# VectorE puts one operation on a pair's outputs behind each copy of a turned tile

## The edit

VectorE's function `outputs(p)` is cut into `output_step(p, x)` with x = 0 to 3. Instead of running as a whole ahead of the first copy, step x runs right behind copy x. The operations, their shapes and their semaphores are the same; for pairs 0 to 3 steps 2 and 3 are empty. No other engine's list is touched.

```diff
-            def outputs(p):
+            def output_step(p, x):
...
-                dve.wait_ge(s["out_hi"], 2 * p + 1)
-                nc.vector.tensor_tensor(xol[:, i // 2, k, b, :], early, xoh[:, i // 2, k, b, :].bitcast(F32),
-                                        ALU.subtract)
-                dve.wait_ge(s["out_hi"], 2 * p + 2)
-                if i < 2:
+                if x == 0:
+                    dve.wait_ge(s["out_hi"], 2 * p + 1)
+                    nc.vector.tensor_tensor(xol[:, i // 2, k, b, :], early, xoh[:, i // 2, k, b, :].bitcast(F32),
+                                            ALU.subtract)
+                elif x == 1 and i < 2:
+                    dve.wait_ge(s["out_hi"], 2 * p + 2)
                     nc.vector.tensor_tensor(t1, x32[:, 2, k, b, :], early, ALU.subtract).then_inc(s["out_lo"], 1)
-                    return
-                nc.vector.tensor_tensor(t2, late, t1, ALU.subtract).then_inc(s["t_sum"], 1)
-                nc.vector.tensor_tensor(xol[:, 3, k, b, :], late, xoh[:, 3, k, b, :].bitcast(F32), ALU.subtract)
-                nc.vector.tensor_tensor(t3, late, t3, ALU.subtract)
-                dve.wait_ge(s["t_sum"], p - 3)
-                nc.vector.tensor_tensor(t4, early, t2, ALU.subtract).then_inc(s["out_lo"], 1)
+                elif x == 1:
+                    dve.wait_ge(s["out_hi"], 2 * p + 2)
+                    nc.vector.tensor_tensor(t2, late, t1, ALU.subtract).then_inc(s["t_sum"], 1)
+                elif x == 2 and i >= 2:
+                    nc.vector.tensor_tensor(xol[:, 3, k, b, :], late, xoh[:, 3, k, b, :].bitcast(F32), ALU.subtract)
+                elif x == 3 and i >= 2:
+                    nc.vector.tensor_tensor(t3, late, t3, ALU.subtract)
+                    dve.wait_ge(s["t_sum"], p - 3)
+                    nc.vector.tensor_tensor(t4, early, t2, ALU.subtract).then_inc(s["out_lo"], 1)
...
             def pair(p):
-                if p >= 0:
-                    outputs(p)
                 for q in range(4):
                     if p >= 0 and p + 1 < PAIRS:
                         copy_turned(p + 1, q)
+                    if p >= 0:
+                        output_step(p, q)
                     if p + 2 < PAIRS and q < 3:
```

## What the kernel has to compute

```
attn: q, k, v (2, 8, 768, 64); scores = q k^T / 8, kept where key < 4 or 0 <= query - key < 128
      a = exp(scores - max) / (sum + 1e-9); out = a v
x    = attn out as (1536, 512)
moe:  P = exp(x w_gate - max), 8 x {P /= rows; P /= columns; P *= N/E}
      x = sum_e P[:, e] * (relu(x w1[e]) w2[e])          w1[e] 512 x 1024, w2[e] 1024 x 512
moe2: (x w_a) * (x w_b) w_out                            d_ff 1536
```

## Baseline

| | us |
|---|---|
| device time, median of 3 runs (range) | 1472.44 (1471.27 to 1473.92) |
| the profiled execution | 1470.91 |
| its span | 1469.1 |
| of it, TensorE busy | 1407.6 (96%) |
| VectorE busy | 802.6 (55%) |
| ScalarE busy | 500.4 (34%) |
| TensorE's mean granted clock | 0.983 of full |

### Its profile

The page is one execution under the profiler, slowest core; times in us unless marked ns, Lnnn a source line. Parts: engine busy times, 40 slices in busy tenths (PEclk is TensorE's granted clock), DMA queues, the critical chain, the costliest instruction groups (busy, mean ns, idle before and its releaser), DMA issues.

```text
span 1469.1 us, 20683 instructions
## 1 busy us (share of the span) xinstructions
PE 1407.6 (96%) x7384; PEld 1255.3 (85%) x7384; DVE 802.6 (55%) x1597; ACT 500.4 (34%) x1085; POOL 208.6 (14%) x284
## 2 busy tenths in 40 slices
PE   5886988999999999999999999999999999999998
PEld 4665877889988899988899988899888989999997
DVE  7886654545454444545445454444545566656664
ACT  5764222223232232322223232232322343332331
POOL 3322101101010110101101011010101321111100
PEclk9987998999999999999999999999999999999999
DMA  4221101010010100001000010100001001011002
GB/s 151 85 63 38 43 15 43 16 43 30 29 34 28 52 29 29 29 29 57 27 30 29 29 57 15 43 29 29 29 29 44 15 30 44 17 42 44 29 1 86
DMA packets 49725, 56.47 MB, mean 38 GB/s; under 512 B 2432, under 2 KB 37376, under 8 KB 49664
## 3 DMA queue, kind: packets, MB, share of 16 engines
q1 hardware_dynamic: 44768, 53.26, 11.3%
q10 hardware_dynamic: 4896, 2.41, 0.6%
HBM read 52.51 MB, written 3.15 MB: 38 GB/s over the span
## 4 chain that ended last, share of the span: by engine, by line
PE 89%; DVE 5%; ACT 3%; issue 2%; POOL 0%; DMA 0%; DVEq 0%; POOLq 0%; ACTq 0%
PE ps L601 29%; PE ps L603 29%; PE ps L602 29%; ACT pr L897 2%; PE ps L545 1%; DVE pr L1227 1%; PE ps L626 1%; PE ps L664 1%; DVE pt L1236 0%; ACT pt L906 0%; PE ps L519 0%; DVE pr L1201 0%; DVE acc L1513 0%; DVE w2l L1190 0%; DVE wsl L1190 0%
## 5 line engine op out<-in xcount | busy, mean ns | idle before, releaser
L601 PE MATMUL ps<-xoh,wsh 128*128 128x384 f32 x1232 | 414.4, 336 | 2.8 <-DVE xol L1519 2.1
L603 PE MATMUL ps<-xol,wsh 128*128 128x384 f32 x1232 | 413.2, 335 | 0.0
L602 PE MATMUL ps<-xoh,wsl 128*128 128x384 f32 x1232 | 413.0, 335 | 0.0
L601 PE MATMUL ps<-w2h,hh 128*128 128x512 f32 x912 | 361.7, 397 | 15.1 <-DVE acc L1500 10.1
L603 PE MATMUL ps<-w2l,hh 128*128 128x512 f32 x912 | 360.6, 395 | 0.0
L602 PE MATMUL ps<-w2h,hl 128*128 128x512 f32 x912 | 360.6, 395 | 0.0
L1503 DVE SCALAR_TENSOR_TENSOR acc<-ps,g_now,acc 128x512 f32<-128x512 f32 x180 | 134.9, 750 | 200.4 <-PE ps L603 200.4
L601 PEld LDWEIGHTS ps<-xoh,wsh 128*128 128x128 f32 x1232 | 231.9, 188 | 7.4 <-issue 2.3
L602 PEld LDWEIGHTS ps<-xoh,wsl 128*128 128x128 f32 x1232 | 231.8, 188 | 3.7
L603 PEld LDWEIGHTS ps<-xol,wsh 128*128 128x128 f32 x1232 | 231.8, 188 | 0.0
L601 PEld LDWEIGHTS ps<-w2h,hh 128*128 128x128 f32 x912 | 172.4, 189 | 54.2 <-DVE acc L1500 11.8
(11 more groups left out here) (140 smaller groups left out, 1334.9 us busy)
## 6 DMA issues: line engine op xcount, KB each, us to landing
raw<-in_w_dram SPq DMA_DIRECT2D x32, 512.0 KB, 3.5
raw<-in_w_dram SPq DMA_DIRECT2D x16, 1024.0 KB, 5.1
rk<-in_k_dram SPq DMA_DIRECT2D x8, 384.0 KB, 4.5
rq<-in_q_dram SPq DMA_DIRECT2D x8, 384.0 KB, 5.4
raw<-in_w_a_dram SPq DMA_DIRECT2D x6, 512.0 KB, 3.5
raw<-in_w_b_dram SPq DMA_DIRECT2D x6, 512.0 KB, 3.8
raw<-in_w_out_dram SPq DMA_DIRECT2D x6, 512.0 KB, 3.5
out_dram<-acc SPq DMA_DIRECT2D x12, 256.0 KB, 2.0
```

Source lines behind the costliest of these rows:

```text
L601: nc.tensor.matmul(o, ah, bh, start=first, stop=False, skip_group_check=True)
L602: nc.tensor.matmul(o, al, bh, start=False, stop=False, skip_group_check=True)
L603: return nc.tensor.matmul(o, ah, bl, start=False, stop=last, skip_group_check=True)
```

## Measured

Change in run time: -0.6%.

| | before | changed |
|---|---|---|
| device time, median us (runs) | 1472.72 (4: 1471.27 to 1473.92) | 1464.14 (4: 1462.41 to 1464.40) |
| profiled execution, us | 1470.91 | 1463.99 |
| its span, us | 1469.1 | 1462.2 |
| TensorE's mean granted clock | 0.983 | 0.992 |

The ratio is 0.994, with a 95% interval of 0.9922 to 0.9957: 8.6 us less, where 6.4 were forecast (1466.0, range 1462.0 to 1471.0).

The account below looks back on a forecast made before the run. The attention was taken as bound by a ring through VectorE, PE and ScalarE, not by TensorE. Gains of 1.8 + 1.74 + 1.2 + 0.7 = 5.4, plus 1.0 for pair 1's clock, make 6.4 us: median 1466.0, range 1462.0 to 1471.0.

Parts of the forecast that it names:

- pair 6: Attention stretch without masks: first copy 2.32 us earlier, `weigh` then waits for out_lo; gain 0.7 us, 2.1 at full clock.
- The ring that is entered at the first mask: Attention chain of VectorE, PE and ScalarE: moving an operation from ahead of the first mask into VectorE's gaps shortens it.
- Pairs 0 to 3: Attention: copy 0.93 us earlier, first mask 0.46; gains 0.36, 0.46, 0.36 and 0.6, sum 1.8 us, plus 1.0 by pair 1's clock.
- The operations fit into VectorE's gaps: Pair 4: four moved operations hidden in VectorE's 2.97 us of gaps but for about 0.1; first mask 1.86 earlier, gain 1.74.
- The clock in pairs 4 to 6: PE's gap ahead of the turn falls from 2.84 to about 0.5 us, but 1.6 ahead of `weigh` come; no gain taken.
- Pair 5: No split behind the fourth copy, so t3 and t4 stand in the path, less 0.3 us; gain 1.2 us.
- The added wait: PE's `weigh` waits 1.6 us for t4 (out_lo) in pair 4; hidden with 0.3 us to spare, nothing to spare in pair 5.
- Rival A: Pairs 4 to 6: late out_lo makes PE wait, its clock falls, `weigh` and next turn slow; 1478 us, chance 0.07.
- Rival B: Attention: operations only move along the ring, VectorE's gaps closing with others'; 2.7 us gain, 1469.7, chance 0.15.
- Rival C: Behind the attention: PE's 3.00 us issue wait ends at its own time, taking the gain back; 1472.4 us, chance 0.08.
- hangs on the end of `weigh`: Behind pair 7's `weigh`: PE's 3.00 us issue wait and the dense stage follow its end, so the gain passes through whole.
- Rival D: Attention: gaps ahead of the turns kept the clock low, now full in all stretches; 10.0 us less, 1462.4, chance 0.15.

Follow-up runs that it names:

- e1: Against the kernel before: only the first copy moved ahead of a pair's output operations, first mask left where it was; 1471.40 us, ratio 0.9994.
- e3: Against the kernel before: the changed order in pairs 4 to 7 alone, pairs 0 to 3 in the old order; 1466.75 us, ratio 0.9968.
- e8: Against the changed kernel: in pairs 4 to 7 t2, late xol, t3 and t4 all behind the fourth copy, so out_lo comes later; 1468.23 us.
- e5: Against the changed kernel: out_lo split in two, t4 behind the third copy with its own semaphore, late xol and t3 behind the fourth; 1462.73 us.
- e6: As the changed kernel with out_lo split in two, plus t1 behind the third copy instead of the second in pairs 0 to 3; 1462.29 us.
- e4: Against the changed kernel: first output operation (xol) ahead of the first copy, not behind it; 1464.46 us, ratio 0.9955 to the kernel before.
- e2: Against the kernel before: the changed order in pairs 0 to 3 alone, pairs 4 to 7 in the old order; 1469.41 us, ratio 0.9983.

## Looking back

### Why the prediction was right, and what was mis-sized

| stretch | forecast gain | measured, from the two traces |
|---|---|---|
| pairs 0 to 3 | 1.8, and 1.0 by the clock in pair 1 | 57.47 - 54.84 = 2.6 |
| pair 4 | 1.74 | 17.38 - 15.37 = 2.0 |
| pair 5 | 1.2 | 16.42 - 14.78 = 1.6 |
| pair 6 | 0.7 | 11.07 - 9.39 = 1.7 |
| sum | 6.4 | 8.0 |

- *The ring that is entered at the first mask* was right. e1 shows it: with the copy moved and the masks left, no gain.
- *Pairs 0 to 3* were right to 0.2 us, the wait that fell to 0.52 and the clock of pair 1 with it. In pairs 0 and 2 the 0.29 gained stand beside 0.36.
- *The operations fit into VectorE's gaps* was right. Pair 4's first mask is 1.85 us earlier (forecast 1.86), and t3 and t4 lie in the wait for the split, which is down from 0.92 to 0.60. That split comes 2.63 us earlier in its stretch.
- *The clock in pairs 4 to 6* is the step that was mis-sized: "I take no gain of the clock there". With the shorter wait the turn behind it takes 1.09 instead of 1.97 us, in pair 4 and in pair 5. e3 shows that this comes from these pairs' own order. In pair 6 it is nearly all of the miss, 1.7 instead of 0.7: the eighteen matmuls of the turns that took 4.70 us in a row take 1.09, 0.98 and 0.55, and `weigh` starts 1.9 us earlier in the stretch, near the bound of 2.1. In pair 4 the 2.0 lie between 1.74 and 2.6.
- *Pair 5* came out at 1.6 instead of 1.2 by terms that partly cancel. The fourth copy came 3.2 us earlier in its stretch and not 1.8, with the turns and scores ahead of it at full clock; t3 and t4 took the 0.93 that were counted. Then VectorE's own rows got longer: the sum of the rows takes 0.67 instead of 0.42 us and the division 3.02 instead of 2.60. The 0.3 us that I credited to the sum's wait for exp aren't borne out: ScalarE's last exp and the read-out of its sum end at 121.15 before, just ahead of the row at 121.18, and now at 114.80, 0.36 us ahead of a row that is longer still.
- *The added wait* of 1.6 us (1.89 measured) was called hidden with 0.3 us to spare in pair 4. It wasn't quite: the low clock behind it made `weigh` 1.4 us longer, and 0.54 us of that reached the ring. In pair 5, where the clock stayed up, VectorE waited for nothing.
- *Rival A* had the right mechanism and a fraction of its price. e8 moves out_lo later and takes back 2.7 us in its stretches, 5 by its median. It didn't turn the sign. (Two slips in it: 3.72 and 0.88 make 4.60 us and not 4.75, and 12 matmuls in 1.63 us aren't full speed, since the same twelve take 1.30 at a clock of 1.00.) *Rival B* is out by the masks and the gaps.
- *Rival C* is out for the time: from the end of pair 6's stretch to the end of the span it is 1330.3 to 1332.6 us in nine of the ten traces, and 1327.3 in the other. But "hangs on the end of `weigh`" isn't borne out. The issue wait was 3.00 and 2.69 us in the two first traces, 1.07 in the second trace of the same changed kernel and 0.52 in e8, where that `weigh` ran at the low clock, and 3.50 in e5. From the *start* of `weigh` to the first product it was 6.2 to 6.8 us in nine traces and 7.3 in e5: a slow `weigh` shortened this wait and delayed the product little. What ends it, no run shows.
- *Rival D*, the full clock everywhere, came within 1.7 us of the measured median; I had it at 0.15, which was low by the rows: the same argument, a long gap that goes, held for most of pairs 4 to 6, and I used it for pair 1 alone.
- The changed kernel's short pauses cost it nothing in pairs 0 to 3: with 0.52, 0.22, 0.82 and 0.56 us in pairs 1 and 2, and similar sums in 0 and 3, its clock was 1.00 there in both traces. But e1, with 0.52, 0.69 and 0.82 us in pair 1 and much the same in 2 and 3, had 0.77 to 0.89. The rule of the Trainium skill that I weighed, in "TensorE: Matmul & The Clock Gate", section "A second HAM failure mode: psum-queue depth-cycling", is borne out by the second and not by the first. My rows of pairs 0 and 2 were too thin an argument against it.

What stays open: how much of e8's 5 us by its medians is more than the spread of the runs; what ends the issue wait; and in how many runs of each order the clock falls. An order in which neither PE nor VectorE waits ahead of pairs 5 and 6 wasn't tried.

### What to carry to other kernels

Among engines that feed each other in small steps, look for the instruction at which the longest chain enters the busiest engine, and put ahead of it only what the chain needs; work for a later stage goes into that engine's waits. Freeing another engine sooner is worth nothing if the next thing that it needs comes no sooner. When a release (here out_lo) travels with the work that is put off, price the wait of the engine behind it, and with TensorE its clock: here PE's waits for a copy of 1.39 us and more had work at half clock behind them, those of 1.62 to 1.89 us ahead of `weigh` in five cases of twelve, at up to about 1 us a stretch.

### What the runs showed of the hardware that was not expected

- TensorE's clock went down behind smaller waits than I had thought. Waits for a copy of 1.39 us (e5, e6), 1.45 and 2.84 (before) had work at 1.2 GHz behind them, but 1.29 in pair 2 of e3 did not (1.00), nor did 0.95 in pair 2 of before. Ahead of `weigh`, 1.62 to 1.89 us had it five times of twelve: the same 1.89 stands ahead of slow work in pair 4 of the changed kernel and ahead of fast work in pair 5. At 0.98 both happened in one kernel: full in pair 2 of e4, low in pairs 1 and 4. And three waits of 0.52, 0.69 and 0.82 us close together stand ahead of low clock in pair 1 of e1; in its pair 0, with 0.36, 0.82 and 0.47, the clock was 1.00. So the length of one wait doesn't decide it in these traces.
- VectorE's division by the row sums (L1227, 128x272) has a median of 355 ns and a longest of 894 in the changed kernel, 698 before. The long ones lie in pair 5, where GpSimd's additions run beside more of them: the eight take 3.02 us and took 2.60. The second line is of e2, whose pair 5 is in the order of before.

```profile
116.08 3.02 DVE L1227 TENSOR_SCALAR pr<-pr,esum 128x272 f32<-128x272 f32 x8
```

```profile
120.04 3.01 DVE L1227 TENSOR_SCALAR pr<-pr,esum 128x272 f32<-128x272 f32 x8
```

GpSimd's four additions (L430 to L435, 0.72 to 0.74 us each) run in the changed kernel from 114.27 to 117.31, beside the division for 1.23 us. Over all ten traces the division goes with this overlap and not with the order: 1.22 to 1.24 us of it and 3.01 to 3.02 us in five (both of the changed kernel, e2, e3, e4), 0.53 to 0.55 and 2.58 to 2.60 in four (before, e1, e5, e8), 0.36 and 2.43 in e6. That costs 0.4 us of pair 5's gain. That the one engine holds up the other is argued from this; no run moves the additions away.
- The same program's profiled span was 1462.2 us once and 1457.0 the other time, of which only 0.6 lies ahead of the first product behind the attention (132.89 and 132.30). The last of the copies at L1504 begins at 223.55 and 220.07: 2.9 of the 5.2 us arose between these two points, with a granted clock of 0.95 against 0.97 (132 to 200 us) and 0.87 against 0.91 (200 to 240).
